# A fused delta-rule attention and two-MLP kernel: the first x halves joined on TensorE, lower inverses read by rows, six loads issued later

## The chip, the cores and the metric

The kernel runs on one core of a Trainium2 chip. The metric is the device time of one execution in microseconds (us). The core has five engines that work side by side: PE (TensorE, matrix products), DVE (VectorE), ACT (ScalarE), POOL (GpSimd) and SP (SyncE, which here only issues DMAs). Each runs its own instructions strictly in order and waits on semaphores for the others.

## The reference, cut to what matters

Three layers follow each other. The attention is a delta rule over S = 768 steps for 4 x 8 heads of width 48, with k normed:

```python
for t in range(S):
    kt, vt, bt = (k_n[:, :, t], v[:, :, t], beta[:, :, t, None])
    y[:, :, t] = np.einsum('bhd,bhde->bhe', q[:, :, t], state)
    v_old = np.einsum('bhde,bhd->bhe', state, kt)
    state = state + bt[:, :, :, None] * np.einsum('bhd,bhe->bhde', kt, vt - v_old)
```

Its output, as x with 3072 tokens x 384 columns, goes through `(x @ w_a) * (x @ w_b) @ w_out` (inner width 1536) and then through `g(x @ w_in) @ w_out2` with `g(h) = max(h, 0) + alpha * min(h, 0)` (inner width 2048). All of it is float32.

## The kernel before, in words

**Attention.** The 768 steps are cut into 12 chunks of T = 64 steps; two chunks are a pair p, so there are six pairs. Inside a chunk the recurrence becomes a unit lower-triangular system per head. For a pair, all its systems of 64 x 64 are cut into diagonal blocks of 32 x 32 and these are inverted on DVE by a *solver* of 36 instructions in one chain (instruction n waits for n-1 through the semaphore `solve`). n = 0 transposes the blocks from `dgc` into `blk`. n = 1 to 14 build inverses of 8 x 8 blocks in `inv` by rows. n = 15 to 18 (L1027, L1031, L1034, L1038) join these to 16 x 16: a product of broadcast views into `prod`, a sum into `mid`, a product with the lower 8 x 8 inverses (L1034), a sum into `inv`. n = 19 to 34 do the same from 16 to 32: four products and sums (L1050, L1054), then four products with the lower 16 x 16 inverse (L1057) and four sums (L1061). n = 35 transposes `inv` into `xt` (L1064). In L1034 and L1057 the lower inverse is read from `inv` by columns, so that consecutive elements of a partition lie 32 floats apart; L1027 and L1050 read `blk` by rows.

With the solver done, chunk c runs the steps H1 (product with the state), H2, H3, H4 (the two-stage solve), HS (state update) and HY (output), each a burst of small float32 matmuls on PE followed by a DVE or ACT instruction that empties the banks. HY's output goes to `y_sb`.

**The two MLPs.** They run in six tiles of 512 tokens. A tile has 68 *units*: A, BB and O for the first MLP (12 of each), H and Y for the second (16 of each). A unit has one weight block of 128 x 384. Every float32 operand is split into a high and a low fp32r part and each product is three matmuls (L510, L511, L512), so a unit of A or BB is nine matmuls of 512 columns. Tile i's x comes from pair i of the attention, and the attention of pair i + 1 is laid beside the units of tile i. So only pair 0 stands alone ahead of the stream of units.

**x for tile 0.** `y_sb` has the heads laid out by half; `x_raw` wants them in rows of 384 over three groups `kc` of 128 partitions. DMAs move them: `x_rows` issues 10 pieces (`x_parts`). For tile 0 this is done twice: for the first 64 tokens of the pair after HY of chunk 0 (10 pieces on SP's queue), and for the second 64 after HY of chunk 1 (3 on SP, 3 on ACT, 4 on POOL). Then for each `kc` ACT casts 512 columns into `x_hi` (L948) and DVE subtracts into `x_lo` (L1224), and PE's unit A 0 begins.

**Weights.** WL n loads the weight block of unit n into a ring of nine (RG = 9), WS n splits it on ACT (L941) and POOL (L1319), WT n stores the split block in DRAM for the later tiles. For n of 9 and more, WL n waits for unit n-9 and for the store of block n-9. In tile 0 the order beside unit m is WL m+9, WS m+4, WT m+3.

**What sets the order.** One list `seq`, written out by hand, gives the order of all work; each engine walks it and takes its own steps. Before the stream it is: transposes of k and q, the Gram products (GK, GQ; for pair 1 GG) and their copies on ACT, the loads LK of k for pairs 0 and 1 (24 DMAs) and nine WL on SP, the solver, then chunks 0 and 1. `("F", bank, n)` are filler matmuls on constant data; they write a bank that nothing reads and wait for solver instruction n.

## Time and profile before

| what | value |
|---|---|
| median of 3 runs | 1033.58 us (1032.94 to 1034.73) |
| the profiled execution | 1034.34 us |
| its span, first to last instruction | 1032.6 us |
| mean granted TensorE clock | 0.993 |
| PE busy / DVE / ACT / POOL | 98% / 55% / 39% / 12% of the span |
| chain that ended last, by engine | PE 94%, DVE 4%, ACT 1%, issue 1% |
| DMA | 203.80 MB, mean 197 GB/s |

"Busy" is the time in which an engine executes; the bracket at the end of a timeline row is the idle time ahead of it and what ended it. `PEclk` is the share of the full TensorE clock (2.4 GHz) that was granted: 1.00 or, at the lower level, 0.50 (1.2 GHz). The profiled execution was 1.74 us longer than its span.

### The profile page before, as it was taken

Reading aid. Unit: us, or ns where it says so; the run is one execution under the profiler, and the core shown is the slowest. Engines: PE = TensorE matmul, PEld = TensorE weight load, DVE = VectorE, ACT = ScalarE, POOL = GpSimd, SP = SyncE. Lnnn points to the kernel's source line nnn. Section 1 sums busy time; section 2 is a strip of 40 time slices with the busy share of each in tenths; the row PEclk is TensorE's granted clock in tenths of the full one; section 3 lists DMA queues with packets and bytes.
Section 4 is the critical chain, followed back from the end, with each engine's and each line's share of the span. In section 5 each row is a group of like instructions: output and inputs, shape, how many; then the busy total and the mean of one; then the engine's idle time right before and its main releaser. Section 6 shows DMA issues by size and latency. Waiting matters only on the chain.

```text
span 1032.6 us, 24023 instructions
## 1 busy us (share of the span) xinstructions
PE 1011.8 (98%) x10069; PEld 848.7 (82%) x10069; DVE 568.4 (55%) x885; ACT 406.9 (39%) x773; POOL 122.9 (12%) x127
## 2 busy tenths in 40 slices
PE   7789999999999999999999999999999999999998
PEld 5558878888888898888889788889888888888898
DVE  7977764563785443596344487445369533322433
ACT  4525445553314355313345322435431443321443
POOL 5325654450000010000001000001000000000000
PEclk8899999999999999999999999999999999999999
DMA  8839997785965565886557596457556446766562
GB/s 131 159 85 314 298 310 268 230 312 193 255 205 161 170 199 184 213 237 178 156 154 244 162 262 177 156 166 215 183 169 196 151 145 189 224 195 191 186 193 77
DMA packets 191690, 203.80 MB, mean 197 GB/s; under 512 B 109168, under 2 KB 139120, under 8 KB 191584
## 3 DMA queue, kind: packets, MB, share of 16 engines
q1 hardware_dynamic: 188896, 200.88, 65.5%
q8 instruction: 81, 1.33, 0.5%
q0 software_dynamic: 928, 1.03, 0.5%
q10 hardware_dynamic: 1760, 0.36, 0.2%
q14 instruction: 25, 0.20, 0.1%
HBM read 166.04 MB, written 31.46 MB: 191 GB/s over the span
## 4 chain that ended last, share of the span: by engine, by line
PE 94%; DVE 4%; ACT 1%; issue 1%; POOL 0%; DMA 0%; DVEq 0%; POOLq 0%; ACTq 0%
PE bank L510 29%; PE bank L512 27%; PE bank L511 27%; PE bank L627 2%; PE bank L539 1%; PE bank L733 1%; PE bank L652 1%; PE bank L677 1%; PE bank L680 1%; PE bank L683 1%; PE bank L698 1%; PE bank L641 1%; PE bank L727 1%; PE bank L730 1%; DVE prod L1057 0%
## 5 line engine op out<-in xcount | busy, mean ns | idle before, releaser
L967 ACT CAST g_hi<-g_sb 128x512 fp32r<-128x512 f32 x168 | 104.2, 620 | 225.7 <-DVE g_sb L1235 140.7
L510 PE MATMUL bank<-x_hi,w_two 128*128 128x512 f32 x432 | 171.3, 397 | 0.7 <-DVE x_lo L1224 0.7
L1240 DVE SCALAR_TENSOR_TENSOR g_sb<-f_sb,neg_alpha,e_sb 128x512 f32<-128x512 f32 x96 | 72.7, 757 | 177.0 <-ACT f_sb L962 176.6
L511 PE MATMUL bank<-x_lo,w_two 128*128 128x512 f32 x432 | 168.5, 390 | 0.0
L512 PE MATMUL bank<-x_hi,w_two 128*128 128x512 f32 x432 | 168.5, 390 | 0.0
L1246 DVE TENSOR_TENSOR g_lo<-g_sb,g_hi 128x512 fp32r<-128x512 f32 x168 | 120.7, 719 | 86.6 <-ACT g_hi L967 86.6
L510 PE MATMUL bank<-w_two,g_hi 128*128 128x384 f32 x384 | 129.2, 336 | 0.4 <-DVE g_lo L1246 0.4
L512 PE MATMUL bank<-w_two,g_lo 128*128 128x384 f32 x384 | 129.4, 337 | 0.0
L511 PE MATMUL bank<-w_two,g_hi 128*128 128x384 f32 x384 | 128.8, 335 | 0.0
L1235 DVE TENSOR_TENSOR g_sb<-e_sb,bank 128x512 f32<-128x512 f32 x72 | 49.4, 687 | 132.2 <-PE bank L512 132.0
L510 PE MATMUL bank<-m_hi,w_two 128*128 128x512 f32 x288 | 118.1, 410 | 0.1
L512 PE MATMUL bank<-m_hi,w_two 128*128 128x512 f32 x288 | 113.4, 394 | 0.0
L511 PE MATMUL bank<-m_lo,w_two 128*128 128x512 f32 x288 | 113.3, 393 | 0.0
L961 ACT ACTIVATE e_sb<-bank 128x512 f32<-128x512 f32 x96 | 57.4, 598 | 138.1 <-PE bank L512 138.1
L955 ACT COPY e_sb<-bank 128x512 f32<-128x512 f32 x72 | 42.4, 588 | 151.7 <-PE bank L512 151.6
L510 PEld LDWEIGHTS bank<-x_hi,w_two 128*128 128x128 f32 x432 | 81.1, 188 | 19.4 <-issue 2.3
L512 PEld LDWEIGHTS bank<-x_hi,w_two 128*128 128x128 f32 x432 | 81.1, 188 | 17.1
L511 PEld LDWEIGHTS bank<-x_lo,w_two 128*128 128x128 f32 x432 | 81.2, 188 | 15.7
L1319 POOL TENSOR_TENSOR w_two<-w_ring,w_two 128x384 fp32r<-128x384 f32 x68 | 80.6, 1192 | 90.1 <-ACT w_two L941 90.1
L510 PE MATMUL bank<-g_hi,w_two 128*128 128x512 f32 x216 | 85.8, 397 | 0.3 <-DVE g_lo L1246 0.3
L511 PE MATMUL bank<-g_lo,w_two 128*128 128x512 f32 x216 | 84.3, 390 | 0.0
L512 PE MATMUL bank<-g_hi,w_two 128*128 128x512 f32 x216 | 84.2, 390 | 0.0
(152 smaller groups left out, 1537.1 us busy)
## 6 DMA issues: line engine op xcount, KB each, us to landing
w_two<-split_scratch SPq DMA_DIRECT2D x340, 384.0 KB, 3.5
split_scratch<-w_two SPq DMA_DIRECT2D x68, 384.0 KB, 4.5
w_ring<-in_moe_w_out_dram SPq DMA_DIRECT2D x28, 192.0 KB, 3.9
q_tok<-in_q_dram SPq DMA_DIRECT2D x24, 192.0 KB, 4.9
out_dram<-o_sb SPq DMA_DIRECT2D x24, 192.0 KB, 3.4
k_tok<-in_k_dram SPq DMA_DIRECT2D x23, 192.0 KB, 4.8
w_ring<-in_moe_w_in_dram SPq DMA_DIRECT2D x16, 192.0 KB, 3.8
x_raw<-y_sb SPq DMA_DIRECT2D x30, 96.0 KB, 2.4
```

The lines of the kernel that those rows point to most:

```text
L510: pe.matmul(dst, lhs_hi, rhs_hi, start=start, stop=False)
L511: pe.matmul(dst, lhs_hi, rhs_lo, start=False, stop=False)
L512: return pe.matmul(dst, lhs_lo, rhs_hi, start=False, stop=stop)
L539: mm = pe.transpose(bk[:, j, i], src[:, 2 * g + j].rearrange("p h t -> p (h t)"), ident[:])
L627: mm = pe.matmul(bk[hf][tok(hf, h), 2 * T * j:2 * T * (j + 1)].rearrange("p (i t) -> p i t", t=T), kt(p, hf, w, e, rows), both, start=True ...
L955: act.copy(e_sb[:, f % 2], h_bank[0][:, :]).then_inc(e_ok, 1)
L961: act.activation(e_sb[:, f % 2], h_bank[f % 2][:, :], ACT.Relu).then_inc(e_ok, 1)
L967: act.copy(g_hi[:, j % GR], g_sb[:, j % GR]).then_inc(gh_ok, 1)
L1235: dve.tensor_tensor(g_sb[:, j % GR], e_sb[:, f % 2], h_bank[1][:, :], ALU.mult).then_inc(g_ok, 1)
L1240: dve.scalar_tensor_tensor(g_sb[:, j % GR], f_sb[:, f % 2], neg_alpha[:, f:f + 1], e_sb[:, f % 2], ALU.mult, ALU.add).then_inc(g_ok, 1)
L1246: dve.tensor_tensor(g_lo[:, s], g_sb[:, s], g_hi[:, s].bitcast(F32), ALU.subtract).then_inc(gl_ok, 1)
L1319: pool.tensor_tensor(w_lo[:, r], w_raw[:, r], w_hi[:, r].bitcast(F32), ALU.subtract).then_inc(lo_ok, 1)
```

## The change

It has three parts.

1. **Solver.** Two new ACT steps, LOW(p, 8) and LOW(p, 16), copy the lower 8 x 8 and 16 x 16 inverses, turned, into `low8` and `low16`, after solver instructions 14 and 18. L1034 and L1057 read these by rows, and wait for the copies (`low_ok`).
2. **x of tile 0.** The 10 DMAs for the second 64 tokens are gone. POOL builds a 0/1 matrix `pick` during the solver of pair 0 (one memset and ten copies, in `dgc`). After HY of chunk 1, PE forms the three groups with two float32 matmuls of 256 columns each (XP). The first half is split by ACT and DVE from `x_raw` (XE), the second from the banks (XS). KI(1) and GM(2) on DVE now come behind XS; GM(3) and HE(1) go beside units 1 and 4.
3. **Loads.** LK(1, 1), the k of the second chunk of pair 1 (6 DMAs), and the weight loads WL 4 to WL 8 are no longer issued ahead of the solver's end but on SP's queue after HS of chunk 0: LK(1, 1), then the ten x DMAs of the first half, then the five weights. SQ(2) and SQ(3) on ACT move to H2 of chunk 0 and H2 of chunk 1. Fillers: three fewer ahead of XT's place (two of its own waits and the last GG's two), none ahead of HS of chunk 1, and the ten ahead of XS are gone.

The diff, cut to its core:

```diff
@@ order of work @@
-        seq += [("LK", p, j) for p in range(2) for j in range(2)] + [("WL", n) for n in range(RG)] + [("VS", 0), ("VS", 1)]
+        seq += [("LK", 0, 0), ("LK", 0, 1), ("LK", 1, 0)] + [("WL", n) for n in range(RS)] + [("VS", 0), ("VS", 1)]
-        seq += [("TRQ", 0), ("TRQ", 1), ("BP", 1), ("TRQ", 2), ("TRQ", 3), ("GQ", 0), ("GQ", 1), ("GC",)]
+        seq += [("TRQ", 0), ("TRQ", 1), ("BP", 1), ("TRQ", 2), ("TRQ", 3), ("GQ", 0), ("GQ", 1)]
+        seq += [("LOW", 0, EB), ("GC",), ("LOW", 0, BB)]
-                seq += [("GG", c, g)] + [("F", 3, 0)] * (3 - g if (c, g) != (2, 0) else 0)
-        seq += [("SQ", 2)]
+                seq += [("GG", c, g)] + [("F", 3, 0)] * (0, 3, 2, 0)[2 * g + c - 2]
-        seq += [("XT", 0)] + [("F", 3, R16 + 14)] * 3 + [("F", 3, ROWS)] * 5
+        seq += [("XT", 0)] + [("F", 3, R16 + 14)] * 2 + [("F", 3, ROWS)] * 2
-        beside0 = {(0, "H2"): [("PT", 0, 1, 1)], (0, "H3"): [("KS", 2), ("SQ", 3)], (0, "HY"): [("XL", 0, 0, T)], ...
-                   (1, "HY"): [("KI", 1), ("GM", 2)]}
+        beside0 = {(0, "H2"): [("PT", 0, 1, 1), ("SQ", 2)], (0, "H3"): [("KS", 2)], (0, "HY"): [("LK", 1, 1), ("XL", 0, 0, T)] + [("WL", n) for n in range(RS, RG)],
+                   ... (1, "H2"): [("PT", 1, 1, 0), ("WS", 1), ("SQ", 3)], ...
-                seq += [(kind, c)] + [("F", 0, 1)] * (3 * (c > 0 or kind not in ("HS", "HY"))) + beside0.get((c, kind), [])
-        seq += [("XL", 0, T, P), ("LV", 2), ("LV", 3), ("WT", 2)] + [("F", 0, 1)] * 10 + [("XS", 0, kc) for kc in range(KC)] + [("HE", 1), ("GM", 3)]
+                seq += [(kind, c)] + [("F", 0, 1)] * (3 * (kind not in ("HS", "HY"))) + beside0.get((c, kind), [])
+        seq += [("LV", 2), ("LV", 3), ("WT", 2)] + [(kind, 0, kc) for kind in ("XP", "XE", "XS") for kc in range(KC)]
+        seq += [("KI", 1), ("GM", 2)]
@@ beside the units @@
+                at[1].append(("GM", 3))
+                at[4].append(("HE", 1))
+            at[s + r8].append(("LOW", p, EB))
+            at[s + r8 + 6].append(("LOW", p, BB))
@@ SP @@
+                    if (p, j) == (1, 1):
+                        for hf in range(2):
+                            sp.wait_ge(*is_full(hf, "HS", 0))
@@ PE @@
+                elif kind == "XP":
+                    kc = st[2]
+                    pe.wait_ge(pick_ok, 1)
+                    pe.wait_ge(y0_free, 4)
+                    for i in range(2):
+                        mm = pe.matmul(x_put(kc), pick[:, kc, i], yv[:, :, kc + i, T:P], start=i == 0, stop=i == 1)
+                    mm.then_inc(xb_full, 1)
@@ ACT @@
+                elif kind == "LOW":
+                    act.wait_ge(solve, NSOL * p + (R8 if n == EB else R16) + 1)
+                    if n == EB:
+                        act.copy(low8[:], bass.AP(inv[:].tensor, EB * SB + EB, [[SB * SB, P], [BB * SB + BB, 2], [1, EB], [SB, EB]])
+                                 ).then_inc(low_ok, 1)
+                    else:
+                        act.copy(low16[:], bass.AP(inv[:].tensor, BB * SB + BB, [[SB * SB, P], [1, BB], [SB, BB]])
+                                 ).then_inc(low_ok, 1)
+                elif kind == "XE":
+                    act.wait_ge(x_ld, 16 * NX)
+                    act.copy(x_chunk(x_hi, kc, 0), x_chunk(x_raw, kc, 0)).then_inc(xe_ok, 1)
+                elif kind == "XS" and st[1] == 0:
+                    act.wait_ge(xb_full, kc + 1)
+                    act.copy(x_chunk(x_hi, kc, 1), x_put(kc)).then_inc(xh_ok, 1)
@@ DVE @@
-                                full_[:, b], bass.AP(inv[:].tensor, o + low + EB, [[SQ, P], [0, EB], [1, EB], [SB, EB]]),
+                                full_[:, b], low8[:, b].unsqueeze(1).to_broadcast([P, EB, EB, EB]),
-                            part, bass.AP(inv[:].tensor, low + BB + 4 * t, [[SQ, P], [1, 4], [0, BB], [SB, L]]),
+                            part, low16[:, 4 * t:4 * t + 4, 0:L].unsqueeze(2).to_broadcast([P, 4, BB, L]),
@@ POOL @@
+            pool.wait_ge(solve, 1)
+            pool.memset(dgc[:].rearrange("p u i -> p (u i)")[:, 0:2 * DM], 0.0).then_inc(gz, 1)
+            pool.wait_ge(gz, 3)
+            for h, e, kc, row, n in x_parts():
+                ins = pool.tensor_copy(pick[:, kc, h // 2 - kc, row:row + n], ident[:, T * y_half(h) + e:T * y_half(h) + e + n])
+            ins.then_inc(pick_ok, 1)
```

## Rows read from the trace of the kernel before

**Rows 1.** The page, part 1: busy time of each engine and its share.
```profile
PE 1011.8 (98%) x10069; PEld 848.7 (82%) x10069; DVE 568.4 (55%) x885; ACT 406.9 (39%) x773; POOL 122.9 (12%) x127
```
**Rows 2.** Waits of PE from 76 us to the end (us, times, longest).
```profile
PE bank L510 <- DVE g_lo L1246: 0.7, 2, 0.4
```
**Rows 3.** The chain that ended last, in order of time: start us, us, what.
```profile
44.24 1.49 POOL r_sb L1309
...
46.28 1.50 PE bank L677 x64
...
59.27 0.88 PE bank L677 x63
...
68.12 0.70 DVE y_sb L1182
...
70.78 2.80 DMA x_raw<-y_sb
73.68 0.63 ACT x_hi L948
74.33 0.70 DVE x_lo L1224
75.08 0.50 PE bank L510
...
140.37 0.43 PE bank L510
```
**Rows 4.** DVE by line, 22.6 to 44.1 us: busy us, mean ns.
```profile
L1057 DVE TENSOR_TENSOR prod<-inv,mid 128x256 f32<-128x256 f32 (+3 forms) x4 | 5.1, 1277 | 0.1
L1050 DVE TENSOR_TENSOR prod<-blk,inv 128x1024 f32<-128x1024 f32 (+3 forms) x4 | 3.3, 826 | 0.1
...
L1034 DVE TENSOR_TENSOR prod<-inv,mid 128x512 f32<-128x512 f32 x2 | 2.0, 1028 | 0.0
L1027 DVE TENSOR_TENSOR prod<-blk,inv 128x512 f32<-128x512 f32 x2 | 1.3, 688 | 0.0
```
**Rows 5.** Timeline of DVE (first two rows) and of POOL (the others).
```profile
20.63 0.26 DVE L1014 TENSOR_TENSOR prod<-blk,inv 128x100 f32<-128x100 f32 x1
...
90.67 1.08 DVE L1014 TENSOR_TENSOR prod<-blk,inv 128x100 f32<-128x100 f32 x1
...
90.36 1.27 POOL L1319 TENSOR_TENSOR w_two<-w_ring,w_two 128x384 fp32r<-128x384 f32 x1 [1.00 <-ACT w_two L941]
...
3.44 0.41 POOL L1271 COPY swapped<-ident 128x64 f32<-128x64 f32 x2
```
**Rows 6.** Timeline of ACT beside the solver.
```profile
27.37 0.58 ACT L848 COPY kq<-bank 128x512 f32<-128x512 f32 x1
...
42.40 0.84 ACT L820 ACTIVATE k_sq<-k_raw 128x768 f32<-128x768 f32 x1
```
**Rows 7.** PE timeline; a stretch of the table by windows; a wait of PE.
```profile
44.24 1.24 PE L641 MATMUL bank<-warm 128*128 128x512 bf16 x5 [2.41 <-DVE inv L1061]
...
46.50:47.00 0.50, 0.50 (x37) 0.50 (x33) 0.47 (x2) 0.00 (x0) 0.50 (x1) 0.50 1.08 354
...
PE bank L727 <- DVE su L1205: 1.2, 1, 1.2
```
**Rows 8.** Timeline of PE: float32 transposes, and fillers ahead of HS.
```profile
8.68 1.04 PE L549 MATMUL bank<-ident,k_tok 128*128 128x128 f32 x8
...
68.00 0.82 PE L641 MATMUL bank<-warm 128*128 128x512 bf16 x3
```
**Rows 9.** SP's queue by time; time to landing of all x pieces.
```profile
57.57 7.19 SPq L394 DMA_DIRECT2D x_raw<-y_sb  x10
...
70.90 8.42 SPq L459 DMA_DIRECT2D v_raw<-in_v_dram  x12
...
DMA to landing us min/median/max: 1.8/2.4/3.2
```
**Rows 10.** Timeline of ACT in tile 0, its longest wait for a weight.
```profile
134.21 0.52 ACT L941 CAST w_two<-w_ring 128x384 fp32r<-128x384 f32 x1 [1.60 <-DMA w_ring<-in_moe_w_a_dram]
```

More of the change, by code:

```diff
@@ L60, in build @@
         spare, kn_bank, b0_bank = (bank[0], bank[2]), bank[3], bank[5]
+        x_bank = (bank[0], bank[1], bank[5])
         ident = sb("ident", [P, P])
@@ L115, in build @@
         dgc = sb("dgc", [P, SB, SB])
+        pick = dgc[:].rearrange("p u i -> p (u i)")[:, 0:2 * DM].rearrange("p (kc i c) -> p kc i c", kc=KC, i=2)
         blk = sb("blk", [P, SB, SB])
@@ L154, in build @@
         x_ld, xh_ok, xl_ok = sem("x_ld"), sem("xh_ok"), sem("xl_ok")
-        x0_ld, xp_ld = [sem(f"x0_ld{kc}") for kc in range(KC)], [sem(f"xp_ld{kc}") for kc in range(KC)]
+        pick_ok, xb_full, xe_ok = sem("pick_ok"), sem("xb_full"), sem("xe_ok")
         e_ok, f_ok, g_ok, gh_ok, gl_ok = (sem(n) for n in ("e_ok", "f_ok", "g_ok", "gh_ok", "gl_ok"))
@@ L386, in build, with x_chunk, x_put, x_rows @@
         NX = len(list(x_parts()))
-        X_SP, X_ACT, X_POOL = (0, 3, 7), (1, 4, 9), (2, 5, 6, 8)
-        XP = [[sum(1 for n, x in enumerate(x_parts()) if x[2] == kc and (n in X_POOL) == gp) for kc in range(KC)] for gp in range(2)]
-        def x_rows(queue, p, lo, hi, some, loaded):
-            yv = y_sb[:].rearrange("p (b u) s -> p b u s", b=B)
-            for h, e, kc, row, n in [list(x_parts())[m] for m in some]:
+        yv = y_sb[:].rearrange("p (b u) s -> p b u s", b=B)
+        def x_chunk(x, kc, e):
+            return x[:, kc].rearrange("p (b s) -> p b s", b=B)[:, :, T * e:T * e + T]
+        def x_put(kc):
+            return x_bank[kc][:, 0:B * T].rearrange("p (b t) -> p b t", b=B)
+        def x_rows(queue, lo, hi):
+            for h, e, kc, row, n in x_parts():
                 queue.dma_start(x_raw[row:row + n, kc].rearrange("p (b s) -> p b s", b=B)[:, :, lo:hi],
                                 yv[T * y_half(h) + e:T * y_half(h) + e + n, :, h // 2, lo:hi]
-                                ).then_inc(loaded[kc] if lo else loaded, 16)
+                                ).then_inc(x_ld, 16)
         def load_tok(queue, kind, p, b):
@@ L417, in load_k @@
             for rows, w, h, t in token_parts():
-                queue.dma_start(k_raw[p % 2][rows, j, w], unit_view(k, h, 2 * p + j)[t, w]).then_inc(k_ld[p % 2], 16)
+                queue.dma_start(k_raw[p % 2][rows, j, w], unit_view(k, h, 2 * p + j)[t, w]
+                                ).then_inc(k2_ld if (p, j) == (1, 0) else k_ld[p % 2], 16)
         NT = len(list(token_parts()))
@@ L494, in _ @@
                         sp.wait_ge(unit_ok, NU * (p - 1) + last_ab + 1)
[L495 removed]
+                    x_rows(sp, lo, hi)
                 elif kind == "OS":
@@ L934, in _ @@
                                  ).then_inc(y0_free if c < 2 else free[b], 1)
-                elif kind == "XL" and st[1] == 0 and st[2]:
-                    act.wait_ge(y0_free, 4)
-                    x_rows(act, *st[1:], X_ACT, x0_ld)
                 elif kind == "WS":
@@ L1220, in _ @@
                     ins.then_inc(free[1], 1)
+                elif kind == "XE":
+                    kc = st[2]
+                    dve.wait_ge(xe_ok, kc + 1)
+                    dve.tensor_tensor(x_chunk(x_lo, kc, 0), x_chunk(x_raw, kc, 0), x_chunk(x_hi, kc, 0).bitcast(F32), ALU.subtract)
+                elif kind == "XS" and st[1] == 0:
+                    kc = st[2]
+                    dve.wait_ge(xh_ok, kc + 1)
+                    dve.tensor_tensor(x_chunk(x_lo, kc, 1), x_put(kc), x_chunk(x_hi, kc, 1).bitcast(F32), ALU.subtract
+                                      ).then_inc(xl_ok, 1)
                 elif kind == "XS":
@@ L1311, in _ @@
                                        ALU.mult).then_inc(v_ok, 1)
-                elif kind == "XL" and st[1] == 0 and st[2]:
-                    pool.wait_ge(y0_free, 4)
-                    x_rows(pool, *st[1:], X_POOL, xp_ld)
                 elif kind == "WS":
```

32 lines of the change are left out of this document (20 added, 12 removed).

## The prediction

> **What bounds the kernel now.** I read four views in this order. The page first: PE is busy for 98% of the span and no other engine above 55% [rows 1]. The waits of PE next, cut at 76 us, where tile 0's stream of units has begun: from there to the end PE waits 0.7 us in all [rows 2]. So a faster DVE, ACT or SP is worth nothing behind 76 us, and the change adds six float32 matmuls and removes some fillers, nothing of the stream. What can be won is the time at which the stream starts. For that the third view, the chain in order of time [rows 3]. It runs through the solver of pair 0 on DVE to 44.1 us, POOL's product that makes the first right side (44.24), H2 of chunk 0 (46.28), the steps of chunks 0 and 1, the DVE copy of HY into `y_sb` (68.12 to 68.82), the DMAs that turn it into x (landed at 73.58), the cast on ACT, the subtraction on DVE, and the third group of unit A 0 on PE at 75.08. Behind that PE does not stop. The fourth view, timelines of each engine, gives the prices. The forecast is therefore: each us taken off between 22 and 75 us is one us off the end, unless the stream then outruns something that today keeps up.
>
> **Part 1, the solver.** L1034 and L1057 read one operand by columns, L1027 and L1050 do the same products on the same numbers of elements with both operands by rows, and the second operand's pattern is alike. The means are 1028 against 688 ns for 512 elements, and 1277 against 826 ns for the four of 256 to 1024 [rows 4]. Once read by rows the first should cost what the second does: 2 x 0.34 + 4 x 0.451 = 2.48 us off. All six lie in one serial chain that PE waits for, so all of it counts for pair 0. For pairs 1 to 5 it lies beside the stream and counts nothing; its cover is the stream itself. There LOW makes ACT wait for DVE, with the copies of the banks queued behind it; in pair 1 the 8 x 8 rows end within 1 us of ACT's getting there, and ACT's pauses in tile 0 are longer than that.
>
> The copies on ACT: LOW 8 can start when instruction 14 ends (22.7), and is read 2.6 us later; ACT has nothing there. LOW 16 starts when instruction 18 ends, 28.6 less the 0.7 just won, so 27.9, and is read nearly 7 us later. But it stands in ACT's queue ahead of the copies of pair 1's transposes, which today start at 27.37 [rows 6]. With its own 0.4 us they start at about 28.4, 1.0 us late, and the filling of the two banks on PE with them. Today that row of copies ends at 42.38, followed by the square (0.84 us), which the change moves away [rows 6]. One us late it ends at 43.4, while H2 now may start at 46.28 - 2.5 = 43.8. Cost nothing, with 0.4 us to spare; that is thin.
>
> POOL builds `pick` in the same stretch, after its loads of v at about 31 us. Its copies cost 0.2 us each [rows 5], ten of them and a memset of 768 columns make some 3 us, all ahead of 44.2: no path there. But they may hold up DVE. A product of 100 elements took 0.26 us alone and 1.08 us where it met a 1.27 us subtraction of POOL [rows 5]: DVE waited until POOL had ended. The Trainium skill, GPSIMD Engine Reference, Key points, says that POOL shares its interfaces to SBUF with VectorE and contends with DVE instructions that read two SBUF inputs. By that rule, taken at its hardest, the whole of POOL's work would be lost again. Against that: only the products have two inputs, half of DVE's time there; and POOL's pieces are 0.2 us, so a product waits for the rest of one and not for 1.27 us. Bounds 0 and 2 us (a memset and half the copies each met in full); nearest is the case of a few pieces met: 0.2 us. Part 1: -2.3 us.
>
> **Part 2, the clock at H2.** Nobody asked for it, but the rows show a price. Between the last filler and solver instruction 34 PE stood still for 2.41 us and again ahead of H2; from 46.2 us the granted clock was 0.50, that is 1.2 GHz [rows 7], and H2 took 1.50 us against 0.88 in the next chunk [rows 3]. Its fillers and the start of H3 were late with it: in all about 1.3 us. The change takes fillers away here (five fewer), but the work of pair 1 on PE comes 1 us later and the solver ends 2.5 us sooner, so the pause shrinks: fillers to about 42.1, H2 at 43.8, 1.6 us. A single pause of 1.2 us did not cost the clock [rows 7]; the 2.41 and what followed did. 1.6 lies between. Bounds -1.3 and 0; I take half: -0.6 us.
>
> **Part 3, x of tile 0,** on the clock of the kernel before. The copy into `y_sb` ends at 68.82 as now. HS of chunk 1 loses the three fillers ahead of it (0.8 us, [rows 8]) and runs 68.0 to 68.9 (0.88, as H2). Then XP. Eight float32 transposes of 128 columns took 1.04 us [rows 8], 0.13 us each; a product of 256 columns is then 0.26 us, the three groups are ready at about 69.4, 70.0 and 70.5. The trace has no full 128 x 128 float32 product; the upper bound I take is double that. The Trainium skill, FP8 and Floating Point Precision, says that true FP32 takes four passes through the array. At 2.4 GHz four passes of 256 columns would be 0.43 us a product, an estimate: the third group ready at 71.5, and x 0.3 us later than below. The rows show transposes at half of that.
>
> ACT first casts the first halves (XE), three of 256 columns: half of 0.63 [rows 3], 0.32 each. They wait for x's first ten DMAs. HS of chunk 0 ends at about 55.1 (the ten start at 57.57, after a copy of 0.7 and HY's two bursts, 0.9 each). LK(1, 1) takes 6 x 0.70 (8.42 for twelve such issues of v, [rows 9]), to 59.3; the ten 7.2, to 66.5; landed 2.4 later [rows 9] at 68.9. ACT is free at 68.6, so this ties with the rest. XE ends at 69.9, the three XS at 70.2, 70.5 and 70.85, DVE follows each by 0.35. PE can start group 0 at 70.6 and then needs 2 x 3 matmuls of 512 columns: five fillers in 1.24 and three in 0.82 give 0.21 each [rows 7, 8], 1.3 us. Group 2 starts at 71.9 and not at 75.08: -3.2 us; with three more handovers of some 0.05 us each, -3.0 us. Bounds: -1.5 (x's DMAs land 1.5 us later) and -3.3.
>
> The ten fillers that go (one pause now of under 1 us, with XP inside) should not cost the clock. KI and GM(2) behind XS run 71.3 to 73.6, as ACT's first copy into `dgc` needs them, 3 us behind the start of unit A 0, as today. HE and GM(3) in the stream fill DVE's pauses. SP: the six DMAs and the five weights take 6.7 us in a stretch where it stood idle for 12 us ahead of 57.57; the load of v starts at 70.9 as before, since three x pieces are gone. Cost nothing so far.
>
> **What is late next.** SP's queue does not move up with the stream by the 3.0 us of this part, since v's loads end at 79.3 on the same clock. In tile 0 ACT already waits for weights, 1.60 us at the worst, at 134.21; that block (unit 32) is then split by ACT and POOL (0.5 + 1.1), ready at 135.8, and PE reads it behind H1 at 140.37 [rows 3, 10]. So 4.6 us are to spare and 3.0 of them go. PE does not stop; cost 0.
>
> **Sum** against the profiled execution's own 1034.34 (span 1032.6 and 1.7 around it): -2.3 - 0.6 - 3.0 = -5.9, so 1028.4. That execution lay 0.76 above the median of the runs shown, 1033.58; from the median the sum is 1027.7.
>
> **Rivals.**
> (a) *The x loads come last.* SP's issues go at 0.85 instead of 0.72 us, or landings take 3.2, and XE waits until 70.4; nothing in XS can pass it in ACT's queue. For: my sum has them tied. Against: fewer bytes move there now. Gain 4.4: 1029.2.
> (b) *POOL's building is paid on DVE* in full (the skill's rule above): 2 us lost, and ACT's copies on the edge. For: the 1.08 us row. Against: short pieces. Gain 4.1: 1029.5.
> (c) *Tile 0 gives part 3 back.* SP's loop of loads and stores is set by the DMA engines, ACT waits 4.6 us for a weight, its bank copies behind it are late and PE stops. For: 1.60 us today. Against: 4.6 us to spare. Gain 2.9: 1030.7.
> (d) *Slower.* The same place, but the later loads also make SP's issues slow, so that v's loads end later than 79.3. From 1.6 us of that on (4.6 - 3.0) PE stops, at first one for one; at 9.5 us of it the loss is 7.9 against a gain of 5.9: 1035.6. It needs issues twice as slow in 20 us.
> (e) *It does not do what it says:* the products by rows stay at 1277 ns, since the output or the other operand sets the pace, and (a) holds with the clock lost: gain 1.5, 1032.1. Against: L1027 and L1050 write the same tile with the same kind of second operand [rows 4].
>
> **Chances.** Forecast 0.62 (both ends of the clock's term in it: 1027.0 to 1028.4, and 1026.2 with every bound at its best), (a) 0.12, (b) 0.08, (c) 0.09, (d) 0.04, (e) 0.05. The range from 1026.2 to 1030.8 holds the first four, with what they may add to each other left out. A measurement of this kernel tells 0.2% (2.1 us) from no change. Faster by more than that, below 1031.5, is the forecast with (a) to (c) less their worst mixtures: 0.87; within: 0.08; slower: 0.05.
>
> **What would show it.** Right: L1034 near 690 and L1057 near 830 ns; `xt` about 2.3 us sooner; a granted clock of 1.00 in H2, or H2 at 1.50 us again; XP's six matmuls within 1.6 us; no x DMA behind `y_sb`'s copy; group 2 of unit A 0 near 69; PE's waits behind that still under 1 us. Wrong: products beside POOL's copies that are longer than those by rows are now (b); ACT's XE released by a DMA after 69 - 2.9 (a); waits of PE or longer waits of ACT for `w_ring` at 120 to 140 us (c, d); a clock of 0.50 over unit A 0.

## The result and the profile after

| | before | changed |
|---|---|---|
| median, nine runs each | 1033.58 us (1032.68 to 1034.73) | 1031.89 us (1029.67 to 1033.99) |
| profiled execution / its span | 1034.34 / 1032.6 us | 1032.42 / 1030.7 us |

The ratio is 0.9983, 95% interval 0.9975 to 0.9992: faster by 0.17%, less than the 0.2% that the prediction called measurable. 1027.7 us was forecast with a range of 1026.2 to 1030.8, so the result lies above the range. In two further series the same kernel had 1033.01 (1030.1 to 1035.9, twelve runs) and 1031.96 (1029.97 to 1033.26, eleven runs). The width is itself a result: single runs of the changed kernel spread over 6 us, and those of before mostly over 2.

Page of the changed kernel, part 1, and from part 3 the queue that brings the engines' instructions; then PE's waits from 76 us.

```profile
PE 1011.1 (98%) x10059; PEld 850.8 (83%) x10059; DVE 553.4 (54%) x888; ACT 412.4 (40%) x788; POOL 122.7 (12%) x134
...
q8 instruction: 81, 1.33, 0.6%
```
```profile
PE bank L532 <- DVE g_lo L1303: 0.7, 2, 0.4
```

The stream of units is untouched (against [rows 1, 2]): everything lies ahead of 76 us, as forecast. DVE by line there, which answers to [rows 4]:

```profile
L1096 DVE TENSOR_TENSOR prod<-blk,inv 128x1024 f32<-128x1024 f32 (+3 forms) x4 | 3.4, 845 | 0.1
L1105 DVE TENSOR_TENSOR prod<-low,mid 128x256 f32<-128x256 f32 (+3 forms) x4 | 3.3, 825 | 0.1
...
L1080 DVE TENSOR_TENSOR prod<-low,mid 128x512 f32<-128x512 f32 x2 | 1.3, 688 | 0.0
L1071 DVE TENSOR_TENSOR prod<-blk,inv 128x512 f32<-128x512 f32 x2 | 1.3, 688 | 0.0
```

The products with the lower inverses now take what the others take, 825 and 688 ns. The chain in order of time, against [rows 3]:

```profile
45.91 0.88 PE bank L702 x61
...
51.78 0.65 PE bank L752 x32
52.62 1.53 issue
54.15 1.95 PE bank L755 x31
56.10 1.89 PE bank L674 x64
...
61.30 0.88 PE bank L702 x61
...
69.23 2.83 PE bank L763 x12
```

The row at 52.62 is the one that nobody foresaw: in the middle of HY of chunk 0 (L752, L755) PE stands for 1.53 us at "issue", released by nothing, then runs HY in 1.95 us and H1 (L674) in 1.89 at half clock.

The table cuts each trace at the same instructions (starts from the timelines; "y copy" is the end of DVE's copy of HY of chunk 1 into `y_sb`; "unit BB 0" is the tenth matmul of the stream; the last mark is its 1441st, behind 480 products of three matmuls each). The kernels below it are explained further down.

| us | solver, `blk` to `xt` | `xt` to H2 | H2 to HS | HS to H2 of chunk 1 | to y copy | to unit BB 0 | to the 1441st matmul | to the end |
|---|---|---|---|---|---|---|---|---|
| before | 27.28 | 2.15 | 7.89 | 5.09 | 9.54 | 7.07 | 354.82 | 601.91 |
| changed | 24.88 | 2.26 | 6.84 | 8.47 | 9.77 | 4.87 | 354.81 | 601.94 |
| changed, second trace (e8) | 24.77 | 2.41 | 6.62 | 5.10 | 9.45 | 6.72 | 354.79 | 601.90 |
| changed, third trace (e16) | 24.87 | 3.47 | 6.64 | 5.09 | 9.76 | 4.87 | 357.21 | 601.89 |
| six weights at the front (e13) | 24.87 | 3.36 | 6.64 | 5.09 | 9.93 | 4.90 | 354.80 | 601.90 |
| e15, 126 more instructions | 24.78 | 4.71 | 8.45 | 6.33 | 9.72 | 6.41 | 354.81 | 601.90 |

The first row to the second: -2.40 +0.11 -1.05 +3.38 +0.23 -2.20 +0.02 = -1.91, the difference of the spans (1.9). Each gain that was forecast is there, and 3.4 us are given back at one place. The three traces of one and the same kernel give back at different places: the first in HY, the second at the x loads, the third ahead of H2 and in tile 0. The smallest value of each column over the changed kernel's three traces (24.77, 2.26, 6.62, 5.09, 9.45, 4.87, 354.79) would make the span 6.0 us shorter than before's, close to the forecast's 5.9; no execution that was traced had them all. That the sums agree is in part luck: the parts are 2.5, 1.3 and 2.2 us where 2.3, 0.6 and 3.0 were forecast.

### The profile page after: what moved, and what is told of

It reads as the page before. It is cut to its first block, busy times and chain, and to the rows that moved or that the text cites. A ratio compares the mean times of both kernels' runs of the same rounds, so it can differ in the third digit from the quotient of the medians.

```text
span 1030.7 us, 24014 instructions
## 1 busy us (share of the span) xinstructions
PE 1011.1 (98%) x10059; PEld 850.8 (83%) x10059; DVE 553.4 (54%) x888; ACT 412.4 (40%) x788; POOL 122.7 (12%) x134
## 3 DMA queue, kind: packets, MB, share of 16 engines
q8 instruction: 81, 1.33, 0.6%
## 4 chain that ended last, share of the span: by engine, by line
PE 95%; DVE 4%; issue 1%; ACT 1%; DVEq 0%
PE bank L532 29%; PE bank L534 27%; PE bank L533 27%; PE bank L649 2%; PE bank L561 1%; PE bank L755 1%; PE bank L674 1%; PE bank L720 1%; PE bank L705 1%; PE bank L702 1%; PE bank L699 1%; PE bank L663 1%; PE bank L749 1%; PE bank L752 1%; DVE prod L1096 0%
```

## The experiments

Four theories. **T1**, PE stops where a part of its own instruction stream ends and the next has come late. **T2**, the late loads collide with HY or x. **T3**, LOW's copies make ACT, and so pair 1's products, late. **T4**, the late weights stall tile 0. The expectations on record use other numbers: in those of e1 to e4 "T1" is T2 here and "T2" is T1 here, and "T4" in those of e5 and e7 is T3 here.

**e1 and e2: where the late k load stands.** e1 issues LK(1, 1) ahead of the solver again; e2 lets it wait for H3 of chunk 0 and not for HS.

```diff
-        seq += [("LK", 0, 0), ("LK", 0, 1), ("LK", 1, 0)] + ...
+        seq += [("LK", p, j) for p in range(2) for j in range(2)] + ...     # e1
-                            sp.wait_ge(*is_full(hf, "HS", 0))
+                            sp.wait_ge(*is_full(hf, "H3", 0))               # e2
```

> The changed kernel, with the six loads of k for the second chunk of pair 1 issued ahead of the solver's end as before; the five late weights stay late. In the changed kernel PE stands still for 1.53 us in the middle of HY's burst of chunk 0 (no releaser), the clock drops behind it, and chunk 1 starts 3.4 us later than the solver's gain had it. Theory T1 (those six loads are what stops PE: they are issued 0.7 us before the pause): the pause and the drop go, the time is 3 to 3.4 us under the changed kernel's 1031.89, about 1028.6. Theory T2 (the pause belongs to PE's own instruction supply at that place of the program, whatever SP does): pause and drop stay, 1031 to 1032. Theory T3 (the late weights or the fillers' removal): as T2.

> The changed kernel, with the six late loads of k let go by H3 of chunk 0 and not by HS, some 4 us sooner (at 47 us). T1 in its narrow form (it takes a load just ahead of a fetch of PE's instructions, which the DMA view shows at 51.7 us): the loads are over by 51 us, no pause in HY, 1028.6. If instead a pause shows up elsewhere, 4 us sooner, loads stop PE wherever they start: 1030 to 1032. T2: the pause stays in HY, 1031 to 1032.

e1: 1033.6 us (1028.99 to 1036.26, twelve runs), ratio 0.9992 (0.9979 to 1.0005). e2: 1031.42 (1029.25 to 1036.59, twelve), 0.9987 (0.9973 to 1.0002). e1's trace has the stop in HY with nothing on SP's queue at that time; e2's has none. So T2 falls for the stop, on one trace of each kernel. The medians alone tell little, as both kernels spread over 7 us.

**e3, e7, e5: the solver part.** e3 is the kernel before with the by-rows products and LOW alone. e7 is the changed kernel without them. e5 is the changed kernel with LOW(0, 16) behind the fourth group of pair 1's transposes on ACT.

```diff
-        seq += [("LOW", 0, EB), ("GC",), ("LOW", 0, BB)]
+        seq += [("LOW", 0, EB), ("GC",)]                                    # e5
-            seq += [("TR", 1, g)] + [("F", 3)] * (2 * (g >= 4))
+            seq += [("TR", 1, g)] + [("F", 3)] * (2 * (g >= 4)) + [("LOW", 0, BB)] * (g == 5)
```

> The kernel before, with the copies of the lower inverses and the products by rows alone; x by DMAs, all loads and fillers as before. Solver 2.4 us shorter in both theories. Since the transposes of pair 1 come later on PE and the solver ends sooner, the pause of PE ahead of H2 shrinks; if the clock then stays at 1.00 in H2 the time is 1033.58 - 2.4 - 1.3 = 1029.9, else 1031.2. T2 would put the pause into HY here too and give 1032 to 1033; T1 and T3 have none.

> The changed kernel without the lower inverses: L1034 and L1057 read by columns as before, no LOW on ACT; x by products and late loads stay. Prices the solver part from the other side: xt comes 2.4 us later, ACT's transposes are on time, the low clock is 10.2 us long. If the solver part brought its 2.4 us, this is 1034.3; if the clock and ACT took most of it back (T4), 1032 to 1033, near the changed kernel.

> The changed kernel, with LOW 16 of pair 0 moved in ACT's queue from ahead of pair 1's transposes to behind the fourth of them (still 4 us before DVE reads it). Theory T4: LOW 16 holds ACT for 0.4 to 1 us, PE stands still for 1 us between the second and third group of transposes, the clock stays at 0.50 for one more interval (13.7 or 17.1 us long in the traces, against 10.2 before), and the Gram products of pair 1 reach H2 of chunk 0 late: from xt's start to H2 it is 2.1 us before, 2.3 in the first trace of the changed kernel, 3.0 to 4.8 in the variants. Under T4 xt to H2 is 2.2 us here, the low clock 10.2 us long, the median 1 us under the changed kernel's. If the length of the low clock is chance alone, nothing changes. The pause in HY (T2) may come or not.

e3: 1032.93 us (1032.5 to 1034.81, eleven runs), 0.9992 (0.9983 to 1.0000), where 1029.9 or 1031.2 was expected. e7: 1034.34 (1031.91 to 1036.4, eleven), 1.0003 (0.9994 to 1.0012). e5: 1032.99 (1029.19 to 1035.94, twelve), 0.9996 (0.9984 to 1.0007). The solver takes 24.76 us in e3 and 27.27 in e7: 2.5 us, the term of the forecast. But e3 gets only 0.4 us of it at the end by the medians (0.8 by the ratio), since `xt` to H2 grew from 2.15 to 4.75 us. Timelines of ACT, the last copies of pair 1's Gram products: before, changed, e3.

```profile
41.63 0.75 ACT L901 COPY kz<-bank 64x256 f32<-64x256 f32 x2
```
```profile
43.59 0.74 ACT L943 COPY kz<-bank 64x256 f32<-64x256 f32 x2
```
```profile
44.76 0.74 ACT L915 COPY kz<-bank 64x256 f32<-64x256 f32 x2
```

They end at 42.4, 44.3 and 45.5 us; the forecast had 43.4. On PE the last products of pair 1 and the fillers behind them stand ahead of H2, and on ACT these copies stand ahead of the one that empties H2's bank. So H2 starts 0.1 us after `xt` is done (2.1 us after its start) or when the fillers end, whichever is later. In the changed kernel's first trace `xt` was later (43.90, H2 at 44.00), in its third the fillers (`xt` done at 43.43, H2 at 44.77). In e3 it was the fillers by far, since e3 keeps the ten of before behind the last product where the changed kernel has four. PE in e3, just ahead of H2:

```profile
43.78 2.11 PE L646 MATMUL bank<-warm 128*128 128x512 bf16 x9 [0.16 <-issue]
45.82 0.88 PE L682 MATMUL bank<-r_sb,xt 32*32 32x48 f32 x64
```

Six fillers fewer would be some 1.4 us less by this row, an estimate. So e3 does not price the solver alone, and the fillers that the change takes away here are a part of what makes the solver's gain arrive.

Of the 1.96 us by which the changed kernel's copies are late, LOW's second copy explains about 1.1; here is ACT in the changed kernel:

```profile
27.95 0.63 ACT L919 COPY low<-inv 128x256 f32<-128x256 f32 x1 [0.39 <-DVE inv L1084]
28.48 1.06 ACT L880 COPY kq<-bank 128x512 f32<-128x512 f32 x2
```

The row of 28.48 began at 27.37 in the kernel before. Behind it the copies took 0.85 us longer than before; in that stretch the granted clock was 0.50 for 13.65 us and not for 10.24. In other traces something ahead of LOW adds to this. PE's timeline at the Gram products GQ of pair 0, kernels before, e3 and e13:

```profile
25.53 0.37 PE L584 MATMUL bank<-kq 48*64 48x64 f32 x2 [0.65 <-issue]
```
```profile
27.95 0.37 PE L589 MATMUL bank<-kq 48*64 48x64 f32 x2 [1.48 <-issue]
```
```profile
27.12 0.37 PE L602 MATMUL bank<-kq 48*64 48x64 f32 x2 [0.94 <-issue]
```

Every one of the twenty traces has this stop, at the same instruction, PE's 705th record; it ends between 25.5 and 28.8 us. Where it ends by 26.3 (before, changed, e6, e14) `xt` to H2 is 2.2 or 2.3 us. In the fourteen traces of a kernel with the short solver where it ends later, `xt` to H2 is 3.0 to 4.75 us in thirteen, and in these the first stretch at half clock lasts 17.07 us. In e8 the stop ended late too (27.1), but that stretch lasted 13.66 us and `xt` to H2 was 2.41. So the length of this stretch tells the slow traces from the others in all seventeen, the stop's end in sixteen. With the long solver the same lateness costs nothing (e7: 26.8 and 2.18; e18: 28.0 and 2.24), since the solver ends 2.5 us later. The solver of before thus covered a front of PE and ACT that varies by 2 to 3 us. This cover does not explain by itself why the kernel before has tight runs: e3 has lost it and eleven runs of it lie within 2.3 us, e7 has it and spreads over 4.5. e5 moved LOW's copy away; by T3 it would have had 2.2 us, and it had 3.16: its last product of pair 1 ended at 43.88, as in e16 with LOW in place (43.87). So T3 is at most a part.

**e4 and e12: what SP issues in which order.** e4 takes XP out and brings the second half of x by DMAs with the ten fillers, as before, with the late loads kept. e12 puts the ten x loads of the first half ahead of the late k load.

```diff
-(0, "HY"): [("LK", 1, 1), ("XL", 0, 0, T)] + ...
+(0, "HY"): [("XL", 0, 0, T), ("LK", 1, 1)] + ...                            # e12
```

> The changed kernel, with the second half of tile 0's x by the ten DMAs and the ten fillers of before in place of the products; XE, XS and all else as changed. The products took 2.83 us on PE (0.47 each) from 69.23, unit A 0 began at 72.06; by DMA the data is there 4.7 us after y_sb's copy. If the products are worth what the trace says (1.9 us), this is 1033.8; if x by DMA is now bound by the late weights and v's loads on SP as well, 1034.5. Should the products be worth nothing, 1031.9. The pause in HY stays (T1 and T2).

> The changed kernel with the ten x loads of the first tile's first half issued ahead of the second k load (then that load, then five weights). Theory A (rival a is real: the k load's issue of 4.7 us ahead of the x loads makes them the last thing the first tile waits for in part of the executions): the x loads are issued 4.7 us earlier, no wait of ScalarE for x_raw over 0.3 us, copy of y_sb to the first product with xb 4.9 us; median 0.5 to 1 us under the changed kernel's, 1031. The k load and the weights stay behind it and the weights' landing is unchanged, so tile 0 can still stall 0 to 3 us. Theory B (nothing ahead of the tile matters beside the stop in HY and tile 0's stalls): same median as the changed kernel within 0.5 us.

e4: 1039.15 us (1038.78 to 1040.43, five runs), 1.0055 (1.0042 to 1.0067), where 1033.8 or 1034.5 was expected. e12: 1038.51 (1037.36 to 1042.63, six), 1.0048 (1.0033 to 1.0063). Waits of PE in e4, then in e12, and ACT in e12:

```profile
PE bank L539 <- DVE x_lo L1287: 7.6, 1, 7.6
```
```profile
PE bank L763 <- ACT y_sb L975: 5.9, 1, 5.9
```
```profile
71.63 0.84 ACT L852 ACTIVATE k_sq<-k_raw 128x768 f32<-128x768 f32 x1 [11.12 <-DMA k_raw<-in_k_dram]
```

In e4 the second half's DMAs stand behind the five weights on SP, so XP and the late loads belong together. e12's expectation failed for a reason it had not looked at: SQ(3) on ACT needs that k load, and the copy into `y_sb` stands behind SQ(3) in ACT's order. The x loads did come first, and ACT waited 11 us for k. That the x loads can be late without this is shown by e8, the changed kernel's second trace: ACT, then SP, then PE.

```profile
67.51 1.02 ACT L984 CAST x_hi<-x_raw 128x256 fp32r<-128x256 f32 x3 [2.77 <-DMA x_raw<-y_sb]
```
```profile
51.47 4.69 SPq L438 DMA_DIRECT2D k_raw<-in_k_dram  x6
56.20 8.05 SPq L414 DMA_DIRECT2D x_raw<-y_sb  x10
```
```profile
PE bank L532 <- DVE x_lo L1276: 1.6, 1, 1.6
```

**e6, e8: all loads at the front, and the changed kernel again.** e6 is e5 with all k and all nine weights at the front.

> As the run before it, and all loads (k, nine weights) issued ahead of the solver's end as in the kernel before. Only solver, order of ACT and x by products remain. If the late loads are worth something (fewer bytes beside v's and the weights' at 40 to 47 us), this is slower than the run before it; if they only push SP's queue into tile 0, it is faster: PE's wait for m_lo of 1.0 us in e1 and ACT's waits for weights go back to those of before. I expect 0 to 0.5 us faster. Pause in HY: if late loads had a part in it, none here.

> The changed kernel again, for its spread on this chip and a second trace. If the pause in HY and the length of the low clock differ from one execution to the next, this trace differs from the first in one or both, and the times spread over more than 3 us (1029.7 to 1034.0 at first), where those of before mostly lie within 0.8. Median 1031.9.

e6: 1033.5 us (1031.31 to 1034.83, eleven runs), 0.9998 (0.9989 to 1.0007), where 0 to 0.5 us less than e5 was expected. e8: 1033.01, 0.9993 (0.9982 to 1.0004). e6's trace has two stops, 2.04 us in H4 and 1.01 in HY of chunk 0, with no late load left: the stops do not need a late load.

**e9, e11: moving the borders.** If the stops come at every 255th record (705, 1470, 1725, 1980, ...), more instructions ahead of the chain must move them to other lines. e9 cuts nine of the 128x512 fillers into four each, the same columns: 54 more records. e10 is the changed kernel with both k loads and six weights at the front; e11 is e10 with e9's cut.

```diff
-                    pe.matmul(bank[st[1]][:, :], warm[:, 0:P], warm[:], start=True, stop=True)
+                    for part in range(4 if len(st) > 2 and st[1] else 1):               # e9, e11
+                        at_ = slice(P * part, P * (part + 1)) if len(st) > 2 and st[1] else slice(0, 4 * P)
+                        pe.matmul(bank[st[1]][:, at_], warm[:, 0:P], warm[:, at_], start=True, stop=True)
-        seq += [("LK", 0, 0), ("LK", 0, 1), ("LK", 1, 0)] + [("WL", n) for n in range(RS)] + ...
+        seq += [("LK", p, j) for p in range(2) for j in range(2)] + [("WL", n) for n in range(6)] + ...   # e10, e11
```

> The changed kernel; each of the nine 128x512 fillers between the second pair's Gram products and the first H1 is cut into four 128x128 fillers of the same columns, which puts 27 more matmuls, 54 more instructions in the trace (a weight load and a product each), ahead of the chain and no more columns. Theory A (TensorE stops where a part of its instruction stream of about 255 instructions ends and the next part has come late): a stop with no releaser, if this trace has one, stands 54 instructions earlier in the program than in the traces so far, not in HY's second line but at about the 13th instruction of HY's first line, or in H4 about 54 instructions before its last ones; the time's median is that of the changed kernel, 1029 to 1035 by single runs. Theory B (the stop belongs to HY's second line, to its bank or operands): it stands at the same line as before, the third instruction of HY's second line. No stop in this trace tells nothing.

> The changed kernel with both k loads of the second pair at the front and six of the nine first weights there too, three behind the first x loads. Theory A (the late weights are what stalls tile 0 in part of the executions, and the late k load is what makes the x loads late): no wait of TensorE for w_ring or m_lo over 0.3 us between the first large product of tile 0 and its 480th, which are 354.8 us apart; copy of y_sb to the first product with xb 4.9 us; median 1031 or less, and a narrower spread than 1029 to 1036. Theory B (the stalls are the chip's, whatever is loaded when): no difference from the run with four weights at the front, 1033.6, same spread. The stop inside HY (3.4 us) can come in either.

> e10's kernel with e9's cut fillers. If both work as thought, the time of e10's kernel: within 1 us of its median. A stop in this trace, if there is one, stands where e9's does: 54 instructions before the third instruction of HY's second line.

e9: 1032.71 us (1031.47 to 1033.58, eleven runs), 0.9986 (0.9977 to 0.9994). e10: 1030.28 (1029.3 to 1031.94, five), 0.9965 (0.9952 to 0.9978). e11: 1032.29 (1030.78 to 1033.26, eleven), 0.9981 (0.9972 to 0.9989). Timelines of PE, e9 and e10:

```profile
61.16 0.28 PE L704 MATMUL bank<-w_sb,gs 32*32 32x48 f32 x5 [1.65 <-issue]
```
```profile
61.32 0.71 PE L701 MATMUL bank<-r_sb,xt 32*32 32x48 f32 x47 [0.31 <-issue]
```

Both stops stand ahead of PE's record 2241, but in e9 that is H3 of chunk 1 and in e10 H4 of the same chunk, 54 records further on in the program. The stop keeps its number and not its line: T1 as written before the run. e9's expectation named the border in HY or H4 of chunk 0; the one that showed was two borders later. e11 was expected within 1 us of e10 and is 2.0 us slower.

**What ends a stop.** The traces also hold the packets that bring PE's instructions (queue 8, 16 KB each, 81 in the changed kernel), one for each border in order. Their start and length are in the trace's DMA records (us):

| trace, border | packet starts | landed | PE goes on | from landing |
|---|---|---|---|---|
| changed, 1725 | 51.74 | 52.88 | 54.15 | 1.27 |
| e6, 1470 | 47.81 | 48.74 | 50.19 | 1.44 |
| e6, 1725 | 53.83 | 54.76 | 56.21 | 1.45 |
| e9, 2235 | 58.79 | 59.67 | 61.16 | 1.48 |
| e17, 1725 | 52.72 | 54.15 | 55.41 | 1.27 |
| e8, 1725, no stop | 48.90 | 50.10 | 51.97 | 1.87 |

Over all twenty traces there are 43 stops of 0.15 us or more at a border, the 20 at record 705 among them, and each one ended 1.24 to 1.62 us after its packet had landed. So what PE waits for in them is its next instructions: T1 is shown, by the place and by the time.

**e13 to e16, e18: does the place decide the time?** e13 repeats e10. e14 cuts only four fillers (24 more records), e15 cuts nine into eight each (126 more). e16 is the changed kernel beside them. e18 is the *kernel before* with seven fillers cut into eight (98 more records).

> e10's kernel once more (both k loads and six of the nine first weights at the front, three behind the x loads), to see whether its 1030.28 stands. If the loads' order is what steadied it: median 1029.8 to 1031, all runs under 1032.5. If 1030.28 was the draw of five runs: 1031.5 or more, with runs above 1034.

> e10's kernel with only the four fillers ahead of the first H1 cut into four each: 12 more matmuls, 24 more instructions ahead of the chain, the same columns. If the borders of TensorE's instruction stream set where it stops: a stop in this trace stands 24 instructions earlier in the program than in e10's (there the second line group of the second chunk's H3), and the median moves by up to 2 us to either side of e10's, like e11's did for 54 (1032.29). If they do not matter for the time: e10's median within 0.5 us.

> e10's kernel with the nine fillers cut into eight of 64 columns each: 126 more instructions ahead of the chain, the same columns. By the count the borders then fall into the middle of HS and of H1, of the second chunk's H3, and not into H4 or HY: stops, if there are any, stand 126 instructions earlier in the program than in e10's trace. The median moves by up to 2 us to either side if the borders matter, and stays within 0.5 us if not.

> The changed kernel beside these. Its median by the runs so far: 1031.9 to 1033.0, single runs 1029.7 to 1035.9. If the stops are the cause of the spread, a stop or a tile-0 stall is in this trace when its profiled time is above 1031, and none when it is near 1029.

> The kernel before with the seven fillers between the second pair's Gram products cut into eight of 64 columns: 98 more instructions ahead of the chain, which brings the borders to about the places of e15. If the borders matter for any kernel of this shape: slower than before by 1 to 4 us, 1034.6 to 1037.6, with stops at the same counts as e15's (1471, 1726, 1981, 2236, give or take the few records that a trace lacks). If only the changed kernel is sensitive: 1033.6, no stops.

| kernel | median us (runs) | ratio (95%) |
|---|---|---|
| e13 | 1029.63 (1029.03 to 1032.69, 7) | 0.9969 (0.9958 to 0.9980) |
| e14 | 1030.43 (1029.5 to 1031.22, 5) | 0.9969 (0.9957 to 0.9981) |
| e15 | 1034.87 (1033.62 to 1039.21, 12) | 1.0015 (1.0006 to 1.0024) |
| e16 | 1031.96 (1029.97 to 1033.26, 11) | 0.9983 (0.9975 to 0.9992) |
| e18 | 1037.94 (1037.15 to 1039.20, 5) | 1.0046 (1.0034 to 1.0059) |

Small matmuls that compute nothing, with the columns of the fillers that they replace, cost e15 5.2 us against e13, and cost the kernel before 4.7 us. Both are more than was expected (up to 2 us, and 1 to 4). Timeline of PE in e15, the stops alone, then in e18:

```profile
49.61 0.44 PE L700 MATMUL bank<-w_sb,gs 32*32 32x48 f32 x18 [1.41 <-issue]
...
58.66 0.26 PE L672 MATMUL bank<-state,kq 48*64 48x48 f32 x2 [0.69 <-issue]
...
71.55 0.20 PE L718 MATMUL bank<-u_sb,k_raw 64*48 64x48 f32 x1 [1.30 <-issue]
```
```profile
49.55 0.36 PE L682 MATMUL bank<-w_sb,gs 32*32 32x48 f32 x13 [0.85 <-issue]
...
58.49 0.20 PE L654 MATMUL bank<-su,kz 48*64 48x48 f32 x1 [0.88 <-issue]
...
63.85 0.61 PE L682 MATMUL bank<-w_sb,gs 32*32 32x48 f32 x36 [1.27 <-issue]
...
72.62 0.25 PE L700 MATMUL bank<-su,k_raw 64*48 64x48 f32 x2 [0.65 <-issue]
```

By number (PE's products, weight loads and waits, counted in order of time) these are PE's records 1471, 1981, 2745 in e15 and 1470, 1980, 2234, 2743 in e18. Over all twenty traces the border stops stand at 705, 1216, 1468 to 1471, 1723 to 1729, 1978 to 1985, 2232 to 2241 and 2743 to 2745: a step of 255, give or take the few records that a trace lacks. The page's row agrees: 81 packets of 1.33 MB on the instruction queue are 16.4 KB each, and PE's 20784 records, waits included, over 81 are 257. So the border exists for every kernel here, and only some places of it cost. The stops in the rows above add up to 3.4 and 3.65 us. In e18 that is the whole difference of its span from before's (1036.2 and 1032.6), and its stretches up to H2 are those of before (27.23 and 2.24 us), so there the cut fillers cost nothing ahead of H2. In e15 the spans differ by 5.5 us from e13's, and of the rest 1.35 us lie between `xt` and H2, where the cut fillers themselves may hold some; the clock was also at 0.50 from 51.6 to 55.0 us.

What is not settled is why the next part is late at a given border. In the changed kernel's trace the 16 KB packet ahead of the stop in HY began at 51.74 us, 3.3 us after PE had passed the border before and when it was already in HS; in e8, the same program, the packet for the same border began at 48.90, 0.8 us after. On the DMA queues nothing moved between 47.2 us and that packet, in either trace. No run put the removed fillers back into the changed kernel, so whether the pauses that they made gave the packets their time is untested.

**e17: nine weights at the front.**

> e10's kernel with all nine first weights at the front, as in the kernel before; nothing but the x loads is left behind the first chunk's chain. If the late weights only cost in tile 0 (2 to 3 us in part of the executions): the time of e10's and e13's kernel, 1029.6 to 1030.3, no wait of TensorE in tile 0. If weights at the front disturb the chain (the kernel with everything at the front had 1033.5 with LOW's second copy moved): 1032 or more.

e17: 1032.92 us (1031.0 to 1035.16, eleven runs), 0.9999 (0.9990 to 1.0008). Waits of PE from 76 to 430 us in e16 (four weights at the front, third trace of the changed kernel) and in e13 (six); then ACT's longest waits for a weight load in the same stretch, e16 and the changed kernel's first trace:

```profile
PE bank L532 <- POOL w_two L1381: 1.1, 2, 0.6
PE bank L532 <- DVE m_lo L1308: 0.5, 1, 0.5
PE bank L532 <- DVE g_lo L1303: 0.4, 1, 0.4
```
```profile
PE bank L528 <- DVE g_lo L1299: 0.4, 1, 0.4
```
```profile
ACT w_two L980 <- DMA w_ring<-in_moe_w_out_dram: 11.6, 8, 1.9
```
```profile
ACT w_two L980 <- DMA w_ring<-in_moe_w_out_dram: 3.2, 3, 1.9
```

T4 fits: with four weights at the front tile 0 took 1.0 (e1), 2.4 (e16), 2.8 (e5) and 3.0 us (e7) longer than 354.8 in four of ten traces, and with six or nine in none of seven (e6, e10, e11, e13, e14, e15, e17). What separates them is ACT's wait for the loads of `w_ring` between 76 and 430 us: 17.5 to 25.3 us in all in these four traces, 11.3 or less in the other sixteen. Four of ten against none of seven could still be chance; that the stalls need late weights is likely, not shown. Nine cost again what six had won: e17's trace has the stop in HY (1.8 us, HS to H2 of chunk 1 7.55 us) and e13's has not. The programs of PE in e1, e10, e13 and e17 are the same instruction by instruction, so the borders are too; yet e10 and e13 with their twelve runs lie under 1032.7 (e14, 24 records more, too), and e1 with four and e17 with nine weights at the front reach 1036 and 1035. Why the count of loads at the front matters for the stops is open.

The best kernel found is that of e10 and e13: 0.9965 and 0.9969 of before, that is 3.5 and 4.0 us, where the change as given has 1.7.

## Why the prediction was wrong

The step that failed first is "each us taken off between 22 and 75 us is one us off the end". It took PE's bursts in that stretch as of fixed length and had no term for a stop between two of PE's own instructions. In the profiled execution the gain was 1.9 us where 5.9 was forecast: of the 4.0 that are missing, 3.4 went in the stop inside HY and the half clock behind it, and 0.8 in part 3, while the clock at H2 gave 0.45 more. In other executions 1.3 us went ahead of H2, 1.85 at the x loads or 2.4 in tile 0.

**Part 1, the solver, -2.3.** Right in itself: -2.40 measured, L1105 825 ns and L1080 688 ns. Rival (b) did not happen; the longest product beside POOL's copies was 0.51 us where 0.43 was due. What failed is the sentence "Cost nothing, with 0.4 us to spare; that is thin." The copies of pair 1 ended at 44.3 us and not 43.4. In the first trace that cost 0.11 us, by luck; in e16, the same kernel, they ended at 45.8, PE reached H2 late with its fillers, and 1.3 of the 2.4 us were gone. The sum took the front of PE and ACT from one execution, in which PE's stop at its 705th record happened to end early (25.5 us) and the low clock lasted 10.24 us. It also counted five fillers fewer ahead of H2, and the list of the change three; the edit takes six away.

**Part 2, the clock at H2, -0.6.** The right side of its bounds, larger: H2 to HS went from 7.89 to 6.6 or 6.8 us, -1.05 to -1.3, with H2 at 0.88 us. That half of the bound had been taken was a guess between two values, and it fell short. In the same trace the clock fell to 0.50 at the stop in HY; windows of the changed kernel ahead of the stop and behind it (length, then busy time of PE, PEld, DVE, ACT and POOL, the granted clock, DMA share, GB/s):

```profile
50.80:52.30 1.50, 1.46 (x96) 1.39 (x96) 0.50 (x2) 0.00 (x0) 0.00 (x0) 1.00 0.05 11
54.10:55.80 1.70, 1.65 (x31) 1.65 (x30) 0.00 (x0) 0.00 (x0) 0.00 (x0) 0.50 0.55 93
```

A clock won at one pause was lost at the next: 1.53 us of standing, and 3.4 us in all. Not each such stop costs the clock: in e9 PE stood for 1.65 us in H3 of chunk 1 and the granted clock stayed at 1.00.

**Part 3, x of tile 0, -3.0.** -2.20 measured. The mis-sized term is XP. Timeline of PE in the changed kernel:

```profile
69.23 2.83 PE L763 MATMUL bank<-y_sb,dgc 128*128 128x256 f32 x12
71.71 0.58 PE L532 MATMUL bank<-x_hi,w_two 128*128 128x512 f32 x1
...
73.27 0.39 PE L532 MATMUL bank<-x_hi,w_two 128*128 128x512 f32 x1
```

The first row has twelve records for six products, two for each, and they start 0.22 us apart: 0.43 us a product, where 0.26 had been taken from transposes. A transpose has one record (eight in the row of [rows 8]), 0.11 us from the next for 128 columns. So the same columns cost a product twice what they cost a transpose, and that was the error. The Trainium skill's statement that true FP32 takes four passes (FP8 and Floating Point Precision, TensorE Precision Notes) had given 0.43 as an estimate, and the trace agrees with it. XP is then on PE's own path, with unit A 0 right behind it. The third group of unit A 0 comes 4.2 us after `y_sb`'s copy, where it was 6.3 before and 3.1 in the forecast; six products at 0.17 us more are 1.0 of that 1.1. In e8 the term was nearly gone (-0.35): rival (a), a late x load, which had 0.12.

**"What is late next ... cost 0"** held in six of ten traces with four weights at the front (one of these, e4, 0.9 us longer at half clock), and in four it cost 1.0 to 3.0 us. That is rival (c): ACT waits for weights and PE for what ACT then does late. Its 3.0 us were the upper end, and its chance of 0.09 was too low: the 4.6 us to spare had been counted on one execution too.

**What had no term at all** is PE's instruction stream. The change takes fillers and a few products away ahead of the chain, some 20 records net (HS of chunk 0 starts at record 1524 to 1530, before at 1548), and every border moves by that along the chain. In the profiled execution it cost 3.4 us, in others nothing. The chances were wrong as a whole: each term was treated as certain because one trace showed its cover, and the spread was taken from the kernel before, whose runs are tighter. The lower end of the range was off as well: the bounds at their best (2.5, 1.3 and 3.3) give 1026.5, not 1026.2.

## What to carry to other kernels

A serial chain on one engine can hide that another engine's front end varies by 2 or 3 us from run to run; before the chain is shortened, look for what ended just ahead of it, and in more than one execution. A wait of PE that the profile puts down to "issue" inside a burst of tiny matmuls may be a border of its instruction stream: look whether the wait ends at the same distance behind a 16 KB instruction packet each time (here 1.24 to 1.62 us), and count the records between such waits (here 255). What to do about it was tested in one direction only: 98 and 126 records more, in tiny matmuls, made the two kernels slower by 4.7 and 5.2 us, while 24 to 54 more left them within 2.7. And of a queue that issues several kinds of loads, ask for each who waits on every engine: the k load that looked free stood ahead of the copy of y.

## What the runs showed of the hardware

In all twenty traces PE's stops in the bursts stand about 255 records apart or a multiple of that, and last 0.2 to 2.3 us; each of the 43 ended 1.24 to 1.62 us after a 16 KB packet of the instruction queue had landed. The kernel before has one too (0.65 us at record 705). Behind the longer ones the granted clock was 0.50 for 3.4 (e15, e17), 6.8 (changed, e1) or 10.2 us (e6), and in e9 not at all. A float32 product of 128 x 128 by 256 columns has two records and took 0.43 us; a float32 transpose of 128 columns has one and took 0.11 us. VectorE's product with one operand read 32 floats apart took 1277 ns where the same by rows took 825, on the mean of four sizes, and 1028 against 688 for 512 elements.
